# The first query and key loads of an attention and MLP kernel cut by image, the first key scaling on GpSimd, and identity transposes on TensorE

### What is the reference?

```
scores = scale * np.matmul(q, k.transpose(0, 1, 3, 2))      # scale = 1/8
thresh = np.max(scores, axis=-1, keepdims=True) - tau
scores = np.where(scores >= thresh, scores, -1000000000.0)
attn = np.exp(scores - max) / (sum + 1e-09)
out  = np.matmul(attn, v)
x = out.transpose(0, 2, 1, 3).reshape(2304, 512)
h = x @ w_in; solu = h * softmax(h); ln = layernorm(solu) * g_ln; y = ln @ w_out
out = softplus(y @ w_in2) @ w_out2
```

### What was edited?

The loads of pairs 0 and 1 are split. SyncE's queue first loads 256 queries of image 0 of each pair (64 KB for each half of the partitions), then tau, then the other 320 queries of image 0, then keys and queries of image 1. ScalarE's queue loads the keys of image 0 only. GpSimd scales the first keys in four instructions of 128x288 (image 0 of both pairs, then image 1 of both), and VectorE's two instructions of 128x576 are gone. TensorE issues 16 transposes of the identity ahead of the first scores, and 8 after each of the first three doubles of scores; nothing reads their output.

```diff
--- before.py
+++ after.py
@@ -28,6 +28,7 @@
 TOKENS = BATCH * SEQ
 LEFT = SEQ % P
 KT = SEQ // P
+HEAD = 2 * P
 HALF = SEQ // 2
 PAIRS = BATCH * HEADS // 2
 PT = 2 * SEQ // P
@@ -194,7 +195,8 @@
         w4_in = [sem(f"w4_in{n}") for n in range(W4_LOADS)]
         ident_made, ones_made = sem("ident_made"), sem("ones_made")
         zero_made, eps_made = sem("zero_made"), sem("eps_made")
-        k_first, k_scaled = sem("k_first"), sem("k_scaled")
+        k_scaled = sem("k_scaled")
+        q_head, q_rest, k_head = [[sem(f"{name}{n}") for n in range(2)] for name in ("q_head", "q_rest", "k_head")]
 
         s_made = sem("s_made")
         top_made = sem("top_made")
@@ -304,19 +306,28 @@
                 slot = pair % 4
                 for half in halves:
                     sp.dma_start(q_images(slot)[half, :, :], q_d[pair, :, :, :]).then_inc(q_in[slot], 16)
-                if pair > 1:
-                    for a, lo, hi, at in k_pieces(pair):
-                        sp.dma_start(k_sb[halves[a], slot, :, lo:hi], k_d[pair, :, :, at:at + hi - lo]
-                                     ).then_inc(k_in[slot], 16)
+                for a, lo, hi, at in k_pieces(pair):
+                    sp.dma_start(k_sb[halves[a], slot, :, lo:hi], k_d[pair, :, :, at:at + hi - lo]
+                                 ).then_inc(k_in[slot], 16)
 
             def load_values(pair):
                 slot = pair % 4
                 sp.dma_start(v_sb[halves[pair % 2], slot, KT, :, :], v_left_d[pair, :, :, :]).then_inc(v_in[slot], 16)
                 sp.dma_start(v_sb[:, slot, 0:KT, :, :], v_main_d[pair, :, :, :, :]).then_inc(v_in[slot], 16)
 
-            load_scores(0)
+            for pair in range(2):
+                for half in halves:
+                    sp.dma_start(q_sb[half, pair, 0:HEAD], q_d[pair, :, 0, 0:HEAD]).then_inc(q_head[pair], 16)
             sp.dma_start(tau_sb[:, :], tau_d.partition_broadcast(P)).then_inc(tau_in, 16)
-            load_scores(1)
+            for pair in range(2):
+                for half in halves:
+                    sp.dma_start(q_sb[half, pair, HEAD:SEQ], q_d[pair, :, 0, HEAD:SEQ]).then_inc(q_rest[pair], 16)
+            for pair in range(2):
+                for a, lo, hi, at in k_pieces(pair):
+                    sp.dma_start(k_sb[halves[a], pair, 1, lo:hi], k_d[pair, :, 1, at:at + hi - lo]
+                                 ).then_inc(k_in[pair], 16)
+                for half in halves:
+                    sp.dma_start(q_images(pair)[half, 1, :], q_d[pair, :, 1, :]).then_inc(q_in[pair], 16)
             load_values(0)
             load_values(1)
             for pair in (2, 3):
@@ -385,6 +396,13 @@
                 pool.wait_ge(w_hi, m + 1)
                 nc.gpsimd.tensor_tensor(lo, src, f32(hi), ALU.subtract).then_inc(w_lo, 1)
 
+
+            for image, loaded in enumerate((k_head, k_in)):
+                for pair in range(2):
+
+                    pool.wait_ge(loaded[pair], 16 * len(k_pieces(pair)))
+                    nc.gpsimd.tensor_scalar(k_sb[:, pair, image, :], k_sb[:, pair, image, :], 1.0 / 8, 1.0,
+                                            ALU.mult, ALU.mult).then_inc(k_scaled, 1)
 
             for group in range(GROUPS):
 
@@ -464,8 +482,8 @@
 
             for pair in range(2):
                 for a, lo, hi, at in k_pieces(pair):
-                    act.dma_start(k_sb[halves[a], pair, :, lo:hi], k_d[pair, :, :, at:at + hi - lo]
-                                  ).then_inc(k_in[pair], 16)
+                    act.dma_start(k_sb[halves[a], pair, 0, lo:hi], k_d[pair, :, 0, at:at + hi - lo]
+                                  ).then_inc(k_head[pair], 16)
             nc.scalar.preload_act_table_set("natural_log_exp_and_others")
 
             def w_high(n):
@@ -676,11 +694,6 @@
             dve.wait_ge(eps_made, 1)
             for slot in range(4):
                 nc.vector.memset(v_sb[halves[1 - slot % 2], slot, KT, :, :], 0.0).then_inc(zero_made, 1)
-            for pair in range(2):
-
-                dve.wait_ge(k_in[pair], 16 * len(k_pieces(pair)))
-                nc.vector.tensor_scalar(k_sb[:, pair, :, :], k_sb[:, pair, :, :], 1.0 / 8, None, ALU.mult
-                                        ).then_inc(k_first, 1)
             dve.wait_ge(tau_in, 16)
 
             def x_low(i, n):
@@ -901,13 +914,19 @@
             def scores(tile):
 
                 slot, t = place(tile)
-                if tile % UNIT < 2:
-                    pe.wait_ge(q_in[slot], 32 * (tile // (2 * UNIT) + 1))
-                    pair = 2 * (tile // UNIT) + tile % 2
-                    if pair < 2:
-                        pe.wait_ge(k_first, pair + 1)
-                    else:
-                        pe.wait_ge(k_scaled, pair - 1)
+                pair = 2 * (tile // UNIT) + tile % 2
+                if pair < 2:
+                    if t == 0:
+                        pe.wait_ge(q_head[pair], 32)
+                        pe.wait_ge(k_scaled, pair + 1)
+                    elif t == HEAD // P:
+                        pe.wait_ge(q_rest[pair], 32)
+                    elif t == KT:
+                        pe.wait_ge(q_in[pair], 32)
+                        pe.wait_ge(k_scaled, pair + 3)
+                elif t == 0:
+                    pe.wait_ge(q_in[slot], 32 * (pair // 4 + 1))
+                    pe.wait_ge(k_scaled, pair + 3)
                 wait(pe, kept_made, tile - 1)
                 if t == KT:
 
@@ -962,10 +981,18 @@
                 if chunk == 2:
                     last.then_inc(o_made, 1)
 
+            def keep_clock(count):
+
+                for n in range(count):
+                    nc.tensor.transpose(l_ps[:, 0:P], ident[:, :], ident[:, :])
+
+            keep_clock(16)
             for v in range(DOUBLES + LAG_T // 2 + LAG_V):
                 for tile in (2 * v, 2 * v + 1):
                     if tile < TILES:
                         scores(tile)
+                if v < LAG_T // 2:
+                    keep_clock(8)
                 old = 2 * v - LAG_T
                 if 0 <= old < TILES:
                     transpose(old)
```

### What did one profiled run look like?

The page is one execution under the profiler, slowest core; times in us unless marked ns, Lnnn a source line. Parts: engine busy times, 40 slices in busy tenths (PEclk is TensorE's granted clock), DMA queues, the critical chain, the costliest instruction groups (busy, mean ns, idle before and its releaser), DMA issues.

```text
span 933.2 us, 15150 instructions
## 1 busy us (share of the span) xinstructions
PE 896.9 (96%) x5416; PEld 740.5 (79%) x5416; DVE 764.9 (82%) x1306; ACT 500.2 (54%) x936; POOL 431.7 (46%) x445
## 2 busy tenths in 40 slices
PE   3899999999999999999999899999999999999997
PEld 1566666666667798998999788989999998989996
DVE  4889989899992948367362699999999999999997
ACT  2677777778773634334242555545545455545443
POOL 0443444444661833142140455656565556556563
PEclk9999999999999999999999999999999999999999
DMA  9234323403210100000000620000000000000000
GB/s 227 81 64 102 77 52 77 103 26 77 95 46 1 34 12 1 1 1 1 1 7 6 225 81 1 35 1 1 35 1 1 35 1 1 34 0 0 34 0 34
DMA packets 29026, 37.56 MB, mean 40 GB/s; under 512 B 3488, under 2 KB 16800, under 8 KB 28960
## 3 DMA queue, kind: packets, MB, share of 16 engines
q1 hardware_dynamic: 28240, 36.12, 14.0%
q10 hardware_dynamic: 720, 0.59, 0.3%
HBM read 31.98 MB, written 4.72 MB: 39 GB/s over the span
## 4 chain that ended last, share of the span: by engine, by line
DVE 49%; PE 44%; issue 4%; DMA 1%; ACT 1%; SPq 0%; POOL 0%; DVEq 0%
DVE g L835 13%; PE y_ps L1015 11%; PE s_ps L921 9%; PE o_ps L959 9%; PE t_ps L932 7%; DVE g_hi L839 7%; DVE g L825 7%; DVE g_lo L841 6%; PE h_ps L896 5%; DVE g L828 5%; DVE x_lo L691 2%; DVE solu L792 1%; DVE st_top L778 1%; DVE ln_lo L754 1%; DVE y_lo L767 1%
## 5 line engine op out<-in xcount | busy, mean ns | idle before, releaser
L433 POOL TENSOR_TENSOR w_lo<-w_raw,w_hi 128x512 fp32r<-128x512 f32 x96 | 131.8, 1373 | 161.3 <-ACT w_hi L613 161.3
L394 POOL TENSOR_SCALAR kept<-kept,inv 128x576 f32<-128x576 f32 x144 | 106.2, 755 | 155.6 <-DVE inv L728 155.6
L493 ACT ACTIVATE expd<-s_ps,ntop 128x576 f32<-128x576 f32 x144 | 104.8, 742 | 78.1 <-DVE ntop L696 78.1
L991 PE MATMUL m_ps<-y_hi,w_lo 128*128 128x384 f32 x384 | 130.9, 341 | 0.0
L991 PE MATMUL m_ps<-y_lo,w_hi 128*128 128x384 f32 x384 | 129.8, 338 | 0.0
L629 ACT ACTIVATE l<-u 128x384 f32<-128x384 f32 x96 | 50.6, 527 | 145.8 <-POOL u L441 145.8
L991 PE MATMUL m_ps<-y_hi,w_hi 128*128 128x384 f32 x384 | 128.5, 335 | 0.0
L441 POOL TENSOR_TENSOR u<-z,consts 128x384 f32<-128x384 f32 x96 | 105.9, 1103 | 41.9 <-ACT z L622 41.8
L696 DVE TENSOR_REDUCE ntop<-s_ps 128x1 f32<-128x576 f32 x144 | 106.1, 755 | 21.4 <-PE s_ps L921 15.1
L1072 PE MATMUL f_ps<-w_hi,g_hi 128*128 128x512 f32 x288 | 115.7, 402 | 8.1 <-DVE g_lo L841 8.1
L835 DVE TENSOR_TENSOR g<-g,l 128x384 f32<-128x384 f32 x96 | 119.1, 1240 | 2.8
(11 more groups left out here) (83 smaller groups left out, 1811.9 us busy)
## 6 DMA issues: line engine op xcount, KB each, us to landing
q_sb<-q_t SPq DMA_DIRECT2D x32, 288.0 KB, 5.2
v_sb<-v_main SPq DMA_DIRECT2D x16, 256.0 KB, 3.2
stage<-w_in SPq DMA_DIRECT2D x16, 256.0 KB, 2.7
w_raw<-w_out SPq DMA_DIRECT2D x8, 512.0 KB, 6.3
out<-o_sb SPq DMA_DIRECT2D x5, 768.0 KB, 3.5
k_sb<-k_t SPq DMA_DIRECT2D x21, 144.0 KB, 4.6
stage<-w_in SPq DMA_DIRECT2D x4, 512.0 KB, 10.1
stage<-w_out SPq DMA_DIRECT2D x4, 512.0 KB, 3.6
```

Of the source, the lines that this page charges most:

```text
L394: nc.gpsimd.tensor_scalar(kept[:, tile % RING, :], kept[:, tile % RING, :], inv[:, group % 2, k:k + 1], 1.0, ALU.mult, ALU.mult).then_inc( ...
L433: nc.gpsimd.tensor_tensor(w4[1][:, n % 2, :], w4_raw[:, n % F2, :], f32(w4[0][:, n % 2, :]), ALU.subtract).then_inc(w4lo_made, 1)
L991: last = nc.tensor.matmul(m_ps[n % 4][:, 0:GC], w[:, k, (n % F2) * P:(n % F2 + 1) * P], y[odd][:, k, :], start=(k == 0 and m == 0), stop=( ...
```

### How long did it take before?

| what | before |
| --- | --- |
| median of 3 runs | 934.86 us |
| the profiled execution's own time; its span | 934.9 us; 933.2 us |
| TensorE (PE) busy | 896.9 us, 96% |
| VectorE (DVE) busy | 764.9 us, 82% |
| ScalarE, GpSimd busy | 500.2 us, 431.7 us |
| queries of pairs 0 and 1 | 4 transfers of 288 KB, both images in each |
| keys of pairs 0 and 1 | 576 KB in 5 transfers, both images in each |
| first 26 us: DMA engines begin to move data | at about 2.0 us |
| 5 to 10 us: rate of all transfers | 213 GB/s |
| granted TensorE clock, first 5 us and every stretch up to 100 us | 1.00 (2.4 GHz) |
| GpSimd's first wait for row sums ends | at 22.83 us |
| chain of waits that ended last: VectorE, TensorE, DMA | 49%, 44%, 1% |

### What did the forecast say?

The loads were taken to bound the first 11 us, then the ring of two PSUM buffers the first doubles. 934.9 - 4.8 - 2.2 = 927.9; with 0.6 taken off the gain, 928.5 us, range 926.3 to 931.5.

### Did it help?

Faster: a run takes 0.74% less time than it did.

The changed kernel takes 928.07 us (median of 6 runs, 927.99 to 928.14), against 934.68 us (median of 6, 934.12 to 937.16). The ratio is 0.9926, 95% interval 0.9913 to 0.9939. The profiled execution has a span of 926.2 us, before 933.2.

A forecast was written before the change was run, and what follows sets the result against it.

The forecast's parts named there:

- two mechanisms: At the kernel's start: smaller first loads start the second score tile 4.8 us earlier; transposes bring faster matmuls, about 2.2 us.
- The loads, forecast 4.8 us: Second score tile: first pieces of 0.54 MB instead of 1.73 MB let it start near 6.6 us, 4.8 us earlier.
- the landing of the keys: Start of the kernel: the five key transfers, issued until 4.07 us, were put as landing at about 6.0 us.
- the late keys (10.80 us): Before the change: keys of pair 1 are there only at 10.80 us, and the second score tile starts at 11.45.
- The pace, forecast 2.2 us: Doubles 0 to 3: if transposes bring faster matmuls forward, each gains 0.4 to 0.8 us, together about 2.2 us.
- 0.6 us for issue and small packets: Allowance on the summed gain: 0.6 us taken off, moving the forecast from 927.9 to 928.5 us.

### Why was the prediction right?

The forecast was 928.5 us, in a range of 926.3 to 931.5; measured were 928.07. Its two mechanisms were right; that the figure came within 0.4 us is in part luck, as the last point shows.

**The main cause.** The first score tiles no longer wait for whole transfers: the second tile, the one that completes the first double (two tiles that TensorE issues together), starts at about 6.9 us instead of 11.45. With the transposes of the identity taken out (16 ahead of the first scores, 8 after each of the first three doubles) and the loads left in pieces, the time was 930.64 us, so the loads carry 4.0 of the 6.6 us (934.68 to 930.64). With the transposes it was 928.07, so the faster matmuls carry the other 2.6. The other way round, the kernel before with all the transposes added and its loads left whole took 932.59 us, 2.1 less than without them. Loads and pace were forecast as separate terms, 4.8 and 2.2 us.

**The loads, forecast 4.8 us, measured 4.5 at the second tile.** The sum went by the bytes that must move first, 0.54 MB instead of 1.73, and put the landing of the keys at about 6.0 us; they were there at 6.40, and that is where the missing 0.3 us went. By then the bytes no longer bind: from 4 to 6 us the DMA engines were busy for 0.64 of the time, before the change for all of it (1.04). One reading was off: the forecast named the late keys (10.80 us), but the row of the second tile names the queries of pair 1 as its last wait. The keys had been scaled only 0.2 us earlier (11.26 against 11.45), so both had to come sooner. A run bears this out. With keys in pieces and queries whole, the keys were being scaled at 9.21 us and the tile still waited for queries until 9.98; the time was 931.34 us. So keys in pieces alone don't give the gain; queries in pieces with whole keys weren't run. The queues share the DMA engines: smaller queries also bring the keys earlier (6.40 us against 9.21). The Trainium skill ("DMA: Bandwidth & Descriptors", "Anatomy of one DMA") gives a transfer issued by GpSimd about 2.0 us of fixed time whatever its size. The transfers here are issued by SyncE and ScalarE, and the trace shows something near it: the 64 KB pieces took 2.6 us from issue to landing and the 16 KB piece of keys 2.2. By that still finer pieces would gain little; none were tried.

**The pace, forecast 2.2 us, measured 2.7 in the trace.** The stretch from the second tile to double 1 shrank from 3.40 to 2.94 us, and the three that follow from 4.34, 4.35 and 4.35 to 3.64, 3.54 and 3.64. The forecast took this term on condition that the transposes bring the faster matmuls forward, and gave no cause for the two paces. The profile of before gives its granted clock as 1.00 in these stretches, yet a double took 2.29 us there and 1.49 later. With the loads in pieces and no transposes of the identity, the first eight real transposes took 1.97 us and the next ones 1.09, close to a factor of two. In the run with only the 16 transposes the granted clock is recorded as 0.50 (1.2 GHz) from 12 to 24 us, with the same doubles of 2.29 us, which ties the slow pace to the lower level. The Trainium skill ("TensorE: Matmul & The Clock Gate", Part 1) states that an idle array runs at 1.2 GHz and one kept busy at 2.4; by that rule the trace agrees.

**The groups of 8 carry half of the pace's gain or more,** which the forecast did not separate. Without any of these transposes, the first attention output was copied at 42.21 us and the time was 930.64; with the 16 ahead alone, 42.56 and 929.90; with the groups of 8 alone, 40.91 and 928.44; with both, 39.59 and 928.07. With the 16 alone the clock was up at 8 us, but TensorE had nothing to do from 8 to 10 us, and the clock was at half from 12 to 24. The 8 fill the gaps between doubles, where TensorE waits for VectorE anyway. What the 16 add to them is 1.3 us by the first output and 0.4 us by the time.

**Little cost from what was added.** The 16 end at 5.73 us, after the first tile's keys were ready at 4.41, so they did hold the first tile (5.65 us against 4.59 without them). But the second tile's keys were ready only at 6.83, and the gain in pace outweighs it. GpSimd had finished the last of its four scalings by 13.4 us, and its first normalization began at 16.25. With the first keys (image 0) scaled on VectorE the first output came at 39.64 us against 39.59, and the time was 927.35 us, 0.7 lower than with GpSimd. Moving the scaling to GpSimd is thus no part of the gain, and whether it costs those 0.7 us stays open.

**Passed on to the end, less 0.3 us.** The shift was 7.2 us at double 5, 6.9 at double 6, 6.9 at the first output and 7.0 in the span. The 0.3 was lost in one wait: in the changed kernel and in all four variants that scale the first keys on GpSimd, TensorE waits 1.22 or 1.23 us ahead of double 6, in the three that scale them on VectorE 0.91. What in VectorE's shorter program does that wasn't tested. The forecast had taken off 0.6 us for issue and small packets, a reason that no row shows. So the figure is near the measured one in part because errors cancel: 0.3 us too much for the loads and this loss of 0.3 on one side, 0.5 too little for the pace on the other, and 0.6 taken off for a reason of its own.

### What carries over to other kernels?

List what the first instruction of the critical engine really reads, and load just that first, on all queues together: a large transfer delays its neighbours as well as its own reader. Then compare the same instruction's duration early and late in the trace; if it falls much, dummy matmuls in the idle time may bring the fast pace forward. Those between the first bursts of work gave half of the gain or more here and cost nothing; those ahead of the work gave little alone, and held the first tile by 1.1 us. Compare variants by a landmark soon after the change as well as by the time, for something unrelated at the far end can be as large as the effect.

### What did the runs show of the hardware that was not expected?

- The column of the granted clock read 1.00 in the first 26 us of the kernel before although its matmuls ran at the slow pace. Durations of equal instructions (2.29 and 1.49 us a double) are the better witness there.
- TensorE's clock can fall late in the kernel for over 3 us. It shows in the profiles of the kernel before (granted clock 0.57 from 924 to 928 us), of the changed one and of the one without transposes, not in the other five. The time of the profiled execution less the start of its first output copy is 888.35 to 888.46 us in these three and 887.25 to 887.44 in the five, so the drop costs about 1.1 us. All eight have TensorE waiting 2.52 to 2.57 us for VectorE just ahead of it, so that wait alone doesn't decide it; what does stayed open.
- A like drop near the middle cost nothing that can be seen. The granted clock was 0.50 from 525 to 527 us in the kernel before, and like drops are in the profiles of the changed one, the one without transposes and the one with whole queries. The last has only this one, and its time less the start of the first output copy is 887.35 us, as in the kernels without any late drop.
- The mean granted clock of an execution doesn't sort the times. Five executions of the kernel before with 1.000 took 934.23 to 935.69 us, seven with 0.996 took 934.63 to 935.53. So up to about 1 us between two medians here stays unexplained.
- Eight transposes at the slow pace took 1.97 us, and fitted into the idle time ahead of the second double with 0.16 us to spare (in the run with the groups of 8 alone).
